# Attention transposes moved directly behind the scores, filler pieces in one row behind them

**Profile.** How to read it: one execution, slowest core, us unless ns; L and a number is a source line. 1 busy time by engine, 2 the same in 40 slices (tenths; PEclk the granted TensorE clock), 3 DMA queues, 4 the chain that set the end, 5 groups by cost and what they waited for, 6 DMA issues and landing times.

```text
span 997.4 us, 17194 instructions
## 1 busy us (share of the span) xinstructions
PE 982.9 (99%) x6442; PEld 916.0 (92%) x6442; DVE 484.7 (49%) x1212; ACT 418.5 (42%) x1017; POOL 238.9 (24%) x326
## 2 busy tenths in 40 slices
PE   6999999999999999999999999999999999999998
PEld 3766899999999999999999999999999999999997
DVE  6788886776767776635667542212212212212211
ACT  4677776566665656433345533112112112112111
POOL 7566544554444454254000000000000000000000
PEclk9999999999999999999999999999999999999999
DMA  8443321121221210021013201001001001001001
GB/s 331 144 132 119 128 65 53 38 65 64 65 65 65 64 41 27 1 85 43 1 47 123 85 1 33 1 1 32 0 0 32 0 0 32 0 0 32 0 0 32
DMA packets 23962, 51.05 MB, mean 51 GB/s; under 512 B 2140, under 2 KB 11484, under 8 KB 23896
## 3 DMA queue, kind: packets, MB, share of 16 engines
q1 hardware_dynamic: 23688, 49.56, 15.1%
q10 hardware_dynamic: 208, 0.63, 0.2%
HBM read 45.30 MB, written 4.87 MB: 50 GB/s over the span
## 4 chain that ended last, share of the span: by engine, by line
PE 96%; DVE 2%; DMA 1%; ACT 1%; issue 0%; DVEq 0%; ACTq 0%
PE ps L619 30%; PE ps L552 19%; PE ps L629 15%; PE ps L567 10%; PE ps L531 5%; PE ps L475 4%; PE ps L489 4%; PE ps L515 4%; PE ps L467 2%; PE ps L505 2%; DMA kb<-cum_parts 0%; DVE xs L933 0%; DMA cum<-f 0%; DVE wtile L968 0%; PE ps L585 0%
## 5 line engine op out<-in xcount | busy, mean ns | idle before, releaser
L619 PE MATMUL ps<-xc,wtile 128*128 128x384 f32 x1728 | 311.1, 336 | 0.0
L619 PEld LDWEIGHTS ps<-xc,wtile 128*128 128x128 f32 x1728 | 301.6, 188 | 5.1
L552 PE MATMUL ps<-xs,wtile 128*128 128x256 f32 x1728 | 226.8, 283 | 0.2 <-DVE xs L933 0.2
L552 PEld LDWEIGHTS ps<-xs,wtile 128*128 128x128 f32 x1728 | 213.1, 189 | 2.0 <-DVE xs L933 0.6
L1055 DVE TENSOR_TENSOR prod_c<-ps,prod_c 128x384 f32<-128x384 f32 x72 | 40.2, 558 | 293.3 <-PE ps L619 293.3
L629 PE MATMUL ps<-wod,uc 128*128 128x512 f32 x648 | 160.7, 393 | 0.0
L629 PEld LDWEIGHTS ps<-wod,uc 128*128 128x128 f32 x648 | 120.5, 188 | 23.6 <-DVE uc L1058 1.3
L395 POOL TENSOR_SCALAR probs<-probs,row_inv 128x128 f32<-128x128 f32 (+2 forms) x144 | 80.8, 572 | 195.3 <-DVE row_inv L887 195.3
L567 PE MATMUL ps<-us,w 128*128 128x256 f32 x864 | 115.6, 283 | 0.9 <-DVE us L987 0.9
L670 ACT ACTIVATE probs<-probs,row_min 128x128 f32<-128x128 f32 (+2 forms) x144 | 84.0, 584 | 66.5 <-DVE row_min L877 65.4
L821 ACT ACTIVATE prod_c<-ps 128x384 f32<-128x384 f32 x72 | 35.4, 492 | 180.4 <-PE ps L619 180.4
(11 more groups left out here) (80 smaller groups left out, 1020.5 us busy)
## 6 DMA issues: line engine op xcount, KB each, us to landing
qk_raw<-qk SPq DMA_DIRECT2D x31, 608.0 KB, 3.8
w_raw<-w_gv SPq DMA_DIRECT2D x12, 512.0 KB, 3.4
v_raw<-v_l SPq DMA_DIRECT2D x16, 320.0 KB, 4.3
out<-act_T SPq DMA_DIRECT2D x18, 256.0 KB, 2.7
w_raw<-w SPq DMA_DIRECT2D x8, 512.0 KB, 4.7
w3T<-w3t SPq DMA_DIRECT2D x7, 512.0 KB, 6.3
wo_raw<-wo SPq DMA_DIRECT2D x12, 256.0 KB, 2.5
wout<-w_out SPq DMA_DIRECT2D x4, 512.0 KB, 6.6
```

Of the source, the lines that this page charges most:

```text
L552: mm = pe.matmul(ps[:, up_bank(n), j * CB:(j + 1) * CB], up_w(t, a, j, kt), xs[:, c % 2, b, kt, :], start=(kt == 0 and x == 0), stop=(kt = ...
L619: mm = pe.matmul(ps[:, slot + j, 0:CC], up_w(t, a, j, kt), xc[:, b, kt, :], start=(kt == 0 and x == 0), stop=(kt == KT - 1 and x == 2))
```

**Starting point.**

| what | value |
|---|---|
| median of the timed runs | 999.67 us |
| profiled execution | 999.32 us, span 997.4 us |
| TensorE matmul busy | 982.9 us (99%), x6442 |
| TensorE weight load busy | 916.0 us (92%) |
| VectorE busy | 484.7 us (49%) |
| ScalarE busy | 418.5 us (42%) |
| GpSimd busy | 238.9 us (24%) |
| mean granted TensorE clock | 1.0 of full speed |
| chain that ended last, by engine | TensorE 96%, VectorE 2%, DMA 1%, ScalarE 1% |

**Task.**

```python
# q, k, v: (4, 8, 576, 64); f: (4, 8, 576)
scores = q @ k^T / sqrt(64)
cum = cumsum(log(clip(f, 1e-4, 1)))
scores = where(causal, -1e9, scores + cum[..., :, None] - cum[..., None, :])
attn = softmax(scores) @ v
x = attn as (2304 tokens, 512)
# first block
a = x @ w1; b = x @ w2            # (512, 1024) each
y = (a * b @ w3) @ w_out          # (1024, 1024), (1024, 512)
# second block
yn = y / sqrt(mean(y*y) + 1e-6) * rms_g
g = yn @ w_gate; val = yn @ w_val # (512, 1536) each
out = (silu(g) * val) @ w_out2    # (1536, 512)
```

**Change tried.** On TensorE the slot's order becomes: scores of group s, transposes of group s-1, all w34 pieces, all first-block pieces, product with v of group s-2. On ScalarE the first-block pieces that stood ahead of the split of the transposes now stand behind it (and behind the weights' part); on VectorE those that stood ahead of the inversion of the row sums now stand behind the inversion, the low part of the transposes and the weights' part. Nothing is computed differently, and no wait is changed.

```diff
--- before.py
+++ after.py
@@ -73,10 +73,6 @@
     W12_SLOT = (*range(11, 21), *range(24, 30))
 
     TAIL_PIECES = range((SLOTS - B_SLOT) * 12 // 5, 3 * STEPS)
-
-    def halves(r):
-        n = (len(r) + 1) // 2
-        return r[:n], r[n:]
 
     def batches_for(c):
 
@@ -589,17 +585,11 @@
             for s in range(SLOTS):
                 if s < GROUPS:
                     scores(s)
-                early, late = halves(b_pieces(s))
-                first, second = halves(w34_pieces(s))
-                for w in first:
-                    w34_piece(w)
-                for m in early:
-                    b_piece(m)
                 if 1 <= s <= GROUPS:
                     probs_transpose(s - 1)
-                for w in second:
+                for w in w34_pieces(s):
                     w34_piece(w)
-                for m in late:
+                for m in b_pieces(s):
                     b_piece(m)
                 if s >= 2:
                     probs_v(s - 2)
```

**Forecast.** TensorE was taken to bound the kernel; some 0.35 us over about 12 slots makes 4 us, with first-block slots adding nothing and next to nothing given back: 1003.5 us, range 999.5 to 1009.

**Outcome.** New time over old: 1.0093, so slower.

The kernel after takes 1008.79 us, the median of 4 runs (1008.63 to 1008.99), against 999.58 us beside it (999.30 to 999.76): 1.0093 times as long, 95% interval 1.0081 to 1.0105. It is 9.2 us slower.

The account below looks back on a forecast made before the run.

Parts of the forecast that it names:

- TensorE has nothing to gain: In attention, TensorE is busy 40.00 of 40.00 us in both stretches, so the change can only open new waits.
- Transposes directly behind the scores: First 23 slots: transposes wait for GpSimd's normalisation, some 0.35 us on average over about 12 slots, 4 us in all.
- First-block slots harmless: Slots filled with first-block pieces: normalised probabilities are ready before the scores end, so the new order should cost nothing.
- Next to nothing given back: Of the 4 us lost to stalls in the first 23 slots, next to nothing is regained; all lies on the path setting the end.
- The rival in the prediction: Earlier transposes shrink VectorE's backlog, normalisation precedes the next scores, no slot stalls; time stays 999.5 us (within 0.2%: 0.25).

**Why the prediction was right in its direction and first term, and wrong in its second.**

**The main cause.** The kernel became 9.2 us slower (1008.79 us instead of 999.58) because the new order opens two kinds of wait on TensorE, an engine that had next to none in attention. A slot is one pass of the attention loop; its filler is a part of w3 times w_out in slots 0 to 22, and pieces of the first block from slot 23 on. About 3 to 4 us come from transposes that wait for GpSimd's normalisation in the slots filled with w3 times w_out: with the filler of these slots alone put back around the transposes, the kernel took 1005.66 us instead of 1008.79. About 6 us come from the slots filled with first-block pieces: with those pieces alone cut in two halves again on the three engines, it took 1002.39 us. Most of the second part is three stalls of 1.5 us, in slots 30, 50 and 70: there the row sums, now inverted earlier, let GpSimd start while VectorE is at a subtraction of tokens, which takes 2.37 us instead of 1.43 beside it, and TensorE waits for the VectorE product that comes late behind.

**The number.** The forecast was 1003.5 us, 3.8 us above the 999.67 of the kernel before, with a range to 1009. That 1008.79 us lies inside it is luck: 6.4 us of the loss come from slots for which the sum had nothing.

**TensorE has nothing to gain.** The argument that TensorE was busy throughout attention, so that a new order can only open waits, held: no slots became shorter by more than 0.04 us but slots 23 and 24, which regain 1.0 us of a lag that had arisen just before.

**Transposes directly behind the scores, in slots 0 to 22 (w3 times w_out): right, and of the right size in the sum.** The prediction took three neighbouring slots, where the transposes would wait 1.3, 0.9 us and nothing, halved the average because a stall gives the next slot's chain time, and arrived at 4 us for some 12 slots. Slot 23 began 4.08 us later than before. The feedback can be seen: slot 13, the one of 1.3 us, lost 0.61 us, as slot 12 had just lost 1.07 us and the normalisation now began 0.2 us after the slot's start instead of 1.26. But the loss is less even than was thought, and that the sum agrees so well is in part luck: slots 12, 13 and 22 have 2.85 us of it, and 15 of the 23 slots lose nothing, as where two filler pieces in the slot before had given the chain time.

**First-block slots harmless: this step failed.** The prediction put the loss of these slots at nothing, and they cost 6.4 us. That rested on one slot (that at 202.16 us), in which the normalised probabilities are in time, and was carried over to all 57 slots of the kind. The check asked only whether the transposes would wait. It did not ask what else stands in the row in other slots, nor what the earlier normalisation would run into. The prediction even said that the normalisation comes earlier, and counted that as a relief. In every twentieth slot it is the cause. The timeline of the kernel after around slot 50, which begins at 262.71 us:

```profile
261.28 1.67 POOL L391 TENSOR_SCALAR probs<-probs,row_inv 128x384 f32<-128x384 f32 x2 [3.79 <-DVE row_inv L874]
...
261.66 2.37 DVE L920 TENSOR_TENSOR xs<-act_T,xs 128x256 fp32r<-128x256 f32 x4
...
262.71 0.28 PE L471 MATMUL ps<-ka,qa 128*128 128x128 f32 x1
...
262.91 0.85 POOL L359 CAST ka<-qk_raw 128x576 fp32r<-128x576 f32 x1
...
263.11 0.28 PE L471 MATMUL ps<-kb,qb 128*128 128x256 f32 x1
...
263.95 0.88 DVE L974 TENSOR_TENSOR us<-prod,us 128x256 fp32r<-128x256 f32 x1
...
264.76 0.28 DVE L864 CUSTOM_DVE_ANT_0 probs<-ps,masks 128x128 f32<-128x128 f32 x1
...
266.72 1.15 DVE L882 TENSOR_TENSOR pT<-ps,pT 128x384 fp32r<-128x384 f32 x2
...
267.79 0.41 DVE L970 TENSOR_TENSOR prod<-ps,prod 128x256 f32<-128x256 f32 x1
...
268.26 1.69 PE L548 MATMUL ps<-xs,wtile 128*128 128x256 f32 x12 [1.22 <-DVE prod L970]
```

and the kernel before at the same place, where the slot begins at 256.75 us:

```profile
255.12 1.43 DVE L933 TENSOR_TENSOR xs<-act_T,xs 128x256 fp32r<-128x256 f32 x4 [0.85 <-ACT xs L712]
...
256.75 0.27 PE L475 MATMUL ps<-ka,qa 128*128 128x128 f32 x1
...
257.34 1.26 POOL L395 TENSOR_SCALAR probs<-probs,row_inv 128x384 f32<-128x384 f32 x2 [5.74 <-DVE row_inv L887]
...
257.60 0.28 DVE L877 CUSTOM_DVE_ANT_0 probs<-ps,masks 128x128 f32<-128x128 f32 x1
...
259.31 0.42 DVE L983 TENSOR_TENSOR prod<-ps,prod 128x256 f32<-128x256 f32 x1 [0.18 <-ACT prod L755]
```

Read it from the top. Before, VectorE split the tokens of the next chunk (xs, 1.43 us) ahead of the inverted sums, and GpSimd, which waits for these, stood idle meanwhile. After, the sums come first, so that GpSimd normalises (261.28) and then converts keys (262.91) while VectorE works on the split. The split takes 2.37 us, the low part behind it 0.88 instead of 0.42, and the mask of the next group begins 2.05 us after the slot's start instead of 0.85. The exponential, the sums and the transposes' low part follow in that order, and only behind them, by the new order, comes the first-block product (267.79). TensorE's row in this slot is the second up product of a step, a down product, and the first up product of the next step, which overwrites what that VectorE product reads; it stands for 1.22 us by the trace, and the slot is 1.5 us longer.

That it is the overlap is shown by a run of the new order in which GpSimd was kept away from the split in these three slots (most of three groups' normalisation left out, the key conversion held back): the split took 1.43 us, the three slots 6.04 to 6.06 us, the kernel 1004.96 us. That the place matters too is shown by a run with the same splits three slots later: still stretched there (2.10 us beside the key conversions), yet the kernel took 1005.06 us and slots 30, 50 and 70 had 6.01 to 6.02 us.

The Trainium skill, page "SBUF — State Buffer", section "Who interferes with whom", states that a VectorE instruction with two SBUF inputs contends with a GpSimd instruction that reads SBUF. The trace agrees: the split subtracts one SBUF tile from another, and took 1.43 us for four beside an idle GpSimd and 2.37 us beside a working one. One by one, only two of the four grew: the first two took 0.48 and 0.41 us beside the multiplication, the others 0.83 us (until after the key conversion had begun) and 0.88 us (beside the conversion).

**"Next to nothing given back": wrong for a quarter of the first loss.** Of the 4.08 us by which slot 23 came late, 1.0 us came back in slots 23 and 24, so that the transposes' waits cost some 3 us in the end.

**The rest of the first-block part.** Beside the three stalls it is slot 25, which became 0.95 us longer (waits of 0.27 us for the normalisation and of 0.21 us for VectorE's product in the trace, where VectorE also splits weights), and about 1.0 us in small amounts over the other slots. Both come from the new order of the first-block pieces: with these pieces cut in two halves again, slot 25 took 5.96 us (5.92 before, 6.87 after), and from slot 26 to slot 79 nothing more was lost (0.03 us). What makes the small amounts is not shown.

**The rival in the prediction,** that an earlier transpose would shorten VectorE's backlog until no slot stalls, did not come about: VectorE was in fact less busy from 60 to 100 us (34.72 instead of 36.12 us of 40), but TensorE completed 191 instructions there instead of 204, so less was done in that time, and over attention the transposes waited 2.4 us for the normalisation.

**What to carry to other kernels.**

Filler between two dependent steps of a full in-order engine is what hides the latency between them; before moving it, compare the time at which the input is ready with the time at which the engine would then ask, in every kind of slot and not in one. When an order makes another engine's work earlier, look for what it will now run beside: a VectorE instruction with two SBUF inputs next to GpSimd work can take much longer (2.37 us instead of 1.43 here), and the queue behind it carries the delay on. Find a loss by the start times of repeated work, slot by slot, as busy times of matmuls hide about half of it.

**What the runs showed of the hardware that was not expected.**

Four VectorE subtractions of 128x256 elements from SBUF to SBUF took 1.43 us with GpSimd idle and 2.37 us beside a GpSimd multiplication and conversion: 0.48, 0.41, 0.83 and 0.88 us, so that the two that ran only beside the multiplication were hardly longer. The two GpSimd multiplications beside them took 1.67 us instead of 1.26 us, and it is the second that grew (1.11 us instead of 0.70). And 4.9 of the 9.6 us by which the span grew were recorded as TensorE busy time, at an unchanged count of instructions and a granted clock of 1.00.
